# The last product of the first MLP with 512 moving columns for two units, and new orders of the engines' calls

### What does this kernel compute?

```python
# r, k, v, w: (4, 8, 768, 48); u: (8, 48)
for t in range(768):                                    # recurrence over the sequence
    y[t] = r[t] @ (state + (u * k[t]) v[t]^T)
    state = w[t][:, None] * state + k[t] v[t]^T
x = y as (3072 tokens, 384)
h = x @ w_in                                            # first MLP, 384 -> 1024
solu = h * softmax(h)
ln = (solu - mean(solu)) / sqrt(var(solu) + 1e-6) * g_ln
x = ln @ w_out                                          # 1024 -> 384: "narrow1"
x = relu(x @ w2_in) ** 2 @ w2_out                       # second MLP, 384 -> 2048 -> 384
```

### What was edited?

narrow1 is left out for even units from unit 2 on, and is made for two units at once in the odd ones, with 512 columns; units 0 and 1 keep one call each with 256. For this ln_hi and ln_lo hold 512 tokens instead of 256, the copies out of PSUM (take_narrow) take 512 columns, the counts of ynew_mm follow, hidden1 waits for ln_hi and ln_lo of the unit before, and y_high waits for each of its three parts by itself. The scratch of the dynamic DMAs in SBUF is set to 1024. All five tables get new positions; two of them stand here as samples.

```diff
+def narrowed(u):
+    return KD * (u + 1 if u < G else G + (u - 1) // G)
...
-        ln_hi, ln_lo = sb("ln_hi", [P, J1, TOK], F32R), sb("ln_lo", [P, J1, TOK], F32R)
+        ln_hi, ln_lo = sb("ln_hi", [P, J1, BLK], F32R), sb("ln_lo", [P, J1, BLK], F32R)
...
 def hidden1(u, t, f):
-                    wait(pe, ynew_ready, u * KD)
+                    wait(pe, ynew_ready, narrowed(u - 1))
+                    wait(pe, lnhi_ready, u * 4)
+                    wait(pe, lnlo_ready, u * 4)
...
 def narrow1(u, d):
-                    pe.wait_ge(ynew_ready, u * KD + 1)
-                rows = slice(d * P, (d + 1) * P)
+                    pe.wait_ge(ynew_ready, narrowed(u - 1) + 1)
+                rows, toks = slice(d * P, (d + 1) * P), y_columns(u)
...
-                    last = mm(flex[:, MLP1 + d % 2, 0:TOK], w[:, j, rows], x[:, j, :], start=n == 0, stop=n == len(terms) - 1)
+                    last = mm(flex[:, MLP1 + d % 2, toks], w[:, j, rows], x[:, j, toks], start=n == 0, stop=n == len(terms) - 1)
...
 def first_mlp(u, at, i):        # TensorE, and the same on ScalarE
-                for d in range(KD):
+                for d in range(KD if u < G or u % G else 0):
...
 def ln_high(u, t):              # ln_low likewise
+                toks = slice(u % G * TOK + t * TT, u % G * TOK + (t + 1) * TT)
...
-            def take_narrow(u, g, d):
-                s.wait_ge(ynew_mm, u * KD + d + 1)
+            def take_narrow(u, d):
+                s.wait_ge(ynew_mm, narrowed(u - 1) + d + 1)
...
-                a(y_new[:, d, g * TOK:(g + 1) * TOK], flex[:, MLP1 + d % 2, 0:TOK], ACT.Copy).then_inc(ynew_ready, 1)
+                a(y_new[:, d, y_columns(u)], flex[:, MLP1 + d % 2, y_columns(u)], ACT.Copy).then_inc(ynew_ready, 1)
...
 def y_high(n):
-                s.wait_ge(ynew_ready, (n + 1 if n < G else (n - 1 + G - 1) * G) * KD)
...
                 for d in range(KD):
+                    s.wait_ge(ynew_ready, n * KD + d + 1)
...
-    nc = bacc.Bacc("TRN2", target_bir_lowering=False, num_devices=1)
+    nc = bacc.Bacc("TRN2", target_bir_lowering=False, num_devices=1, dynamic_dma_scratch_size=1024)
...
 SP_AT, turn 0
-    {"load_w": 2, "load_odd": 5, "load_k": 3, "repack": 6, "load_r": 0, "load_v": 7, "load": {5: 1, 6: 4, 7: 8, 8: 9}},
+    {"load_w": 3, "load_odd": 1, "load_k": 0, "repack": 6, "load_r": 2, "load_v": 8, "load": {5: 4, 6: 5, 7: 7, 8: 9}},
 PE_AT, turn 1
-    {"level": ((1, 0), (4, 6), (10, 12), (11, 13), (15, 14), (16, 17)), "bonus": (5, 3), "k_natural": 19, "output": 22, "state": 26, "read_state": 21,
-     "hidden1": ((2, 7), (8, 9)), "ln": (18, 20), "narrow": (23, 24, 25)},
+    {"level": ((4, 1), (7, 3), (10, 11), (12, 13), (15, 14), (16, 17)), "bonus": (6, 2), "k_natural": 19, "output": 22, "state": 26, "read_state":
+     21, "hidden1": ((0, 5), (8, 9)), "ln": (18, 20), "narrow": (23, 24, 25)},
```

More of the change, by code:

```diff
@@ new lines @@
+    {"load_w": 0, "load_odd": 3, "load_k": 1, "repack": 5, "load_r": 2, "load_v": 8, "keep": {8: 6}, "load": {9: 4, 10: 7}},
+    {"load_w": 6, "load_odd": 13, "load_k": 8, "repack": 14, "load_r": 11, "load_v": 16, "keep": {9: 1, 10: 3, 11: 5, 12: 12, 14: 15, 13: 17},
+     "load": {11: 0, 12: 2, 13: 4, 14: 7, 15: 9, 16: 10}},
+    {"load_w": 11, "load_odd": 8, "load_k": 14, "repack": 19, "load_r": 21, "load_v": 20, "keep": {17: 2, 15: 3, 16: 6, 18: 9, 19: 10, 20: 15, 22:
+     17, 21: 18}, "load": {17: 0, 18: 1, 19: 4, 20: 5, 21: 7, 22: 12, 23: 13}, "load_w2": {16: 16}},
@@ new lines @@
+    {"load_w": 11, "load_odd": 9, "load_k": 7, "repack": 15, "load_r": 1, "load_v": 12, "keep": {23: 3}, "load_w2": {17: 0, 18: 2, 20: 4, 19: 5,
+     21: 6, 22: 8, 23: 10, 25: 13, 24: 14, 26: 16}},
+    {"load_w": 6, "load_odd": 9, "load_k": 4, "repack": 10, "load_r": 11, "load_v": 12, "store": 0, "load_w2": {4: 1, 3: 2, 5: 3, 6: 5, 7: 7, 8:
+     8, 9: 13, 10: 14}},
+    {"load_w": 1, "load_odd": 2, "load_k": 3, "repack": 9, "load_r": 10, "load_v": 11, "load_w2": {11: 0, 12: 4, 13: 5, 14: 6, 15: 7, 16: 8, 17:
+     12, 18: 13}},
@@ L63 @@
 ]
 PE_AT = [
-    {"level": ((3, 0), (4, 6), (5, 9), (8, 11), (10, 13), (12, 14)), "bonus": (2, 7), "k_natural": 15, "output": 16, "state": 17, "read_state": 1},
-    {"level": ((1, 0), (4, 6), (10, 12), (11, 13), (15, 14), (16, 17)), "bonus": (5, 3), "k_natural": 19, "output": 22, "state": 26, "read_state": 21,
-     "hidden1": ((2, 7), (8, 9)), "ln": (18, 20), "narrow": (23, 24, 25)},
-    {"level": ((4, 8), (10, 11), (16, 20), (17, 23), (21, 26), (22, 27)), "bonus": (3, 2), "k_natural": 31, "output": 34, "state": 37, "read_state":
-     33, "hidden1": ((1, 5), (14, 15)), "ln": (30, 35), "narrow": (38, 39, 40), "up": (0, 6, 9, 13, 19, 24, 28, 36), "down": (-1, 7, 12, 18, 25, 29,
-     32, 41)},
@@ L71 @@
[L71 to L82, removed]
+    {"level": ((4, 0), (5, 6), (7, 9), (8, 10), (11, 13), (12, 14)), "bonus": (3, 1), "k_natural": 15, "output": 16, "state": 17, "read_state": 2},
@@ new lines @@
+    {"level": ((4, 1), (7, 3), (10, 11), (12, 13), (15, 14), (16, 17)), "bonus": (6, 2), "k_natural": 19, "output": 22, "state": 26, "read_state":
+     21, "hidden1": ((0, 5), (8, 9)), "ln": (18, 20), "narrow": (23, 24, 25)},
+    {"level": ((5, 7), (11, 8), (16, 23), (17, 24), (21, 27), (22, 29)), "bonus": (6, 2), "k_natural": 32, "output": 35, "state": 38,
+     "read_state": 34, "hidden1": ((0, 4), (14, 15)), "ln": (30, 36), "narrow": (39, 40, 41), "up": (1, 3, 9, 13, 20, 25, 28, 37), "down": (18, 10,
+     12, 19, 26, 31, 33, 42)},
@@ new lines @@
+    {"level": ((5, 7), (9, 10), (12, 13), (16, 14), (23, 22), (26, 25)), "bonus": (6, 8), "k_natural": 31, "output": 35, "state": 38,
+     "read_state": 33, "hidden1": ((0, 3), (18, 21)), "ln": (34, 39), "narrow": (24, 15, 36), "up": (2, 4, 11, 19, 27, 30, 37, 40), "down": (1, 17,
+     20, 28, 29, 32, 41, 42)},
+    {"level": ((6, 4), (7, 5), (12, 14), (13, 15), (22, 21), (24, 23)), "bonus": (8, 3), "k_natural": 31, "output": 35, "state": 38, "read_state":
+     34, "hidden1": ((9, 10), (18, 19)), "ln": (30, 36), "narrow": (39, 40, 41), "up": (0, 2, 16, 20, 25, 28, 32, 37), "down": (1, 11, 17, 26, 27,
+     29, 33, 42)},
@@ new lines @@
+    {"level": ((4, 3), (6, 12), (13, 18), (17, 19), (25, 24), (26, 27)), "bonus": (8, 5), "k_natural": 34, "output": 38, "state": 41,
+     "read_state": 36, "hidden1": ((0, 11), (20, 21)), "ln": (28, 37), "narrow": (9, 7, 33), "up": (2, 10, 14, 22, 29, 31, 35, 39), "down": (1, 15,
+     16, 23, 30, 32, 40, 42)},
+    {"level": ((1, 0), (4, 7), (11, 12), (14, 13), (19, 20), (21, 22)), "bonus": (6, 5), "k_natural": 28, "output": 34, "state": 40, "read_state":
+     32, "hidden1": ((2, 8), (17, 18)), "ln": (29, 33), "narrow": (37, 38, 41), "up": (3, 9, 15, 23, 26, 30, 35, 39), "down": (10, 16, 24, 25, 27,
+     31, 36, 42)},
@@ L83 @@
 ]
 DVE_AT = [
[L85 to L101, removed]
@@ L102 @@
-    {"bonus": (2, 0), "carry": ((3, 1), (6, 5), (9, 8), (19, 13), (24, 18), (34, 30)), "w_products": 4, "scores": ((7, 10), (11, 12), (20, 17), (23,
-     21), (28, 29)), "output": 40, "state": 45, "x_low": 46, "max": (14, 26), "gate": (16, 31), "variance": (25, 35), "normalise": (32, 36), "ln_low":
-     (39, 41), "square": (15, 22, 27, 33, 37, 38, 42, 43), "y_low": 44},
+    {"bonus": (0, 2), "carry": ((1, 5), (4, 8), (7, 10), (12, 16), (18, 20), (13, 28)), "w_products": 3, "scores": ((11, 9), (14, 15), (21, 17),
+     (22, 19), (23, 24)), "output": 30, "state": 32, "x_low": 34, "piece": {0: 25, 1: 26, 2: 27, 3: 29, 4: 31, 5: 33}, "masks": 6},
@@ new lines @@
+    {"bonus": (1, 0), "carry": ((3, 2), (6, 5), (12, 8), (15, 13), (18, 22), (34, 32)), "w_products": 4, "scores": ((9, 11), (19, 20), (21, 26),
+     (23, 27), (25, 29)), "output": 37, "state": 41, "x_low": 39, "max": (10, 16), "gate": (17, 28), "variance": (24, 31), "normalise": (30, 33),
+     "ln_low": (35, 36), "y_low": 42, "piece": {6: 7, 7: 14, 8: 38, 9: 40}},
+    {"bonus": (1, 0), "carry": ((3, 2), (5, 6), (10, 11), (16, 18), (20, 25), (41, 39)), "w_products": 4, "scores": ((15, 21), (17, 29), (24, 31),
+     (26, 33), (32, 37)), "output": 46, "state": 48, "x_low": 49, "max": (8, 23), "gate": (14, 35), "variance": (27, 40), "normalise": (36, 43),
+     "ln_low": (44, 47), "square": (9, 12, 22, 30, 38, 42, 50, 51), "y_low": 52, "piece": {10: 7, 11: 13, 12: 19, 13: 28, 14: 34, 15: 45}},
@@ new lines @@
+    {"bonus": (0, 2), "carry": ((3, 4), (9, 7), (12, 10), (18, 21), (23, 25), (36, 41)), "w_products": 6, "scores": ((13, 14), (15, 16), (27, 28),
+     (31, 30), (34, 33)), "output": 47, "state": 52, "x_low": 51, "max": (8, 32), "gate": (19, 38), "variance": (26, 40), "normalise": (42, 43),
+     "ln_low": (48, 50), "square": (17, 22, 24, 35, 39, 46, 49, 53), "piece": {16: 1, 17: 5, 18: 11, 19: 20, 20: 29, 21: 37, 22: 44, 23: 45}},
+    {"bonus": (1, 0), "carry": ((3, 2), (6, 5), (10, 12), (16, 18), (21, 22), (26, 32)), "w_products": 4, "scores": ((8, 9), (11, 13), (19, 23),
```

(75 more changed lines are left out.)

### What did one profiled run look like?

How to read it: one execution, slowest core, us unless ns; L and a number is a source line. 1 busy time by engine, 2 the same in 40 slices (tenths; PEclk the granted TensorE clock), 3 DMA queues, 4 the chain that set the end, 5 groups by cost and what they waited for, 6 DMA issues and landing times.

```text
span 794.4 us, 25802 instructions
## 1 busy us (share of the span) xinstructions
PE 749.0 (94%) x10624; PEld 636.6 (80%) x10624; DVE 494.4 (62%) x1075; ACT 445.0 (56%) x967; POOL 155.4 (20%) x242
## 2 busy tenths in 40 slices
PE   2659999999899999999999999999999999999997
PEld 2549788789798888888788888788888889888886
DVE  6795986876558657647747646855745852543333
ACT  5786876765556746644745645664654762433322
POOL 5342140231311312211412220312320310000000
PEclk9988999999999999999999999999999999999999
DMA  6605725945443551742542443534254333344652
GB/s 178 215 23 197 255 73 198 340 175 204 176 144 124 200 204 50 234 144 89 200 153 100 166 173 127 194 116 144 98 197 145 120 122 126 119 159 142 213 189 93
DMA packets 34021, 125.54 MB, mean 158 GB/s; under 512 B 5104, under 2 KB 10608, under 8 KB 33904
## 3 DMA queue, kind: packets, MB, share of 16 engines
q1 hardware_dynamic: 33264, 123.13, 44.2%
q10 hardware_dynamic: 640, 0.75, 0.3%
HBM read 105.39 MB, written 17.30 MB: 154 GB/s over the span
## 4 chain that ended last, share of the span: by engine, by line
PE 76%; DMA 7%; DVE 7%; issue 4%; ACT 3%; SPq 3%; DVEq 0%; ACTq 0%
PE hid L667 23%; PE acc L684 22%; PE flex L648 11%; PE flex L617 8%; PE flex L547 4%; DMA w<-split_w 3%; PE flex L631 2%; PE flex L587 1%; PE flex L574 1%; DMA split_w<-w 1%; PE flex L562 1%; DVE r_t L839 1%; ACT r_right L1056 1%; SPq L405 1%; DVE ruk L779 1%
## 5 line engine op out<-in xcount | busy, mean ns | idle before, releaser
L667 PE MATMUL hid<-y_hi,w 128*128 128x512 f32 (+1 forms) x624 | 202.5, 382 | 4.9 <-DMA w<-split_w 3.6
L684 PE MATMUL acc<-g_hi,w 128*128 128x512 f32 (+1 forms) x624 | 200.1, 380 | 2.0 <-DVE g_lo L928 1.5
L1291 POOL TENSOR_TENSOR k_t<-k_t,w_up 128x256 f32<-128x256 f32 x120 | 85.6, 728 | 297.3 <-PE flex L547 254.2
L924 DVE TENSOR_TENSOR act<-act 128x512 f32<-128x512 f32 (+1 forms) x104 | 69.4, 667 | 114.9 <-ACT g_hi L1056 114.7
L667 PEld LDWEIGHTS hid<-y_hi,w 128*128 128x128 f32 x624 | 115.2, 188 | 28.6 <-DMA w<-split_w 4.9
L684 PEld LDWEIGHTS acc<-g_hi,w 128*128 128x128 f32 x624 | 115.2, 189 | 24.2 <-issue 2.2
L1056 ACT ACTIVATE r_right<-r_t 64x256 f32<-64x256 f32 x240 | 100.1, 417 | 35.1 <-DVE r_t L839 31.7
L684 PE MATMUL acc<-g_lo,w 128*128 128x512 f32 (+1 forms) x312 | 116.8, 374 | 0.0
L667 PE MATMUL hid<-y_lo,w 128*128 128x512 f32 (+1 forms) x312 | 116.7, 374 | 0.0
L1056 ACT ACTIVATE act<-hid 128x512 f32<-128x512 f32 (+1 forms) x104 | 58.6, 564 | 100.4 <-PE hid L667 99.9
L648 PE MATMUL flex<-ln_hi,out_hi 128*128 128x256 f32 x288 | 82.0, 285 | 0.5 <-DVE ln_lo L908 0.5
(11 more groups left out here) (114 smaller groups left out, 1198.6 us busy)
## 6 DMA issues: line engine op xcount, KB each, us to landing
w<-split_w SPq DMA_DIRECT2D x88, 768.0 KB, 4.5
split_w<-w SPq DMA_DIRECT2D x16, 768.0 KB, 5.9
r_t<-in_rT SPq DMA_DIRECT2D x11, 512.0 KB, 5.6
w_t<-in_wT SPq DMA_DIRECT2D x11, 512.0 KB, 5.0
...
```

Source lines behind the costliest of these rows:

```text
L667: last = mm(hid[:, cols], w2[:, step % RING, w, k * P:(k + 1) * P], y[:, k, cols], start=n == 0, stop=n == len(terms) - 1)
L684: last = mm(acc[:, d, cols], w2[:, step % RING, w, rows], gx[:, step % 2, cols], start=j == 0 and n == 0, stop=j == final and n == 2, skip ...
L924: e.tensor_tensor(act[:, step % 2, cols], act[:, step % 2, cols], act[:, step % 2, cols], ALU.mult).then_inc(g_ready, 1)
L1291: e.tensor_tensor(halves(k_t[K_BUF[l + 1]][:, half(h)], l)[:, :, 0, :], left, right_w, ALU.mult).then_inc(k_ready[h], 1)
```

### How fast was the old version?

| what | before |
|---|---|
| median of three runs | 795.85 us |
| the profiled execution: its own time, its span | 796.15 us, 794.4 us |
| mean granted clock of TensorE | 0.991 |
| TensorE matmuls busy | 749.0 us, 94% of the span |
| TensorE weight loads busy | 636.6 us, 80% |
| VectorE / ScalarE / GpSimd busy | 494.4 / 445.0 / 155.4 us |
| mean DMA rate | 158 GB/s |
| chain that ended last, TensorE's share | 76% |
| of it: up (L667), down (L684), narrow1 (L648) | 23%, 22%, 11% |

### What was predicted before the run?

The prediction took TensorE to bound the kernel: 795.85 us before, less 4.7 us for the wide narrow1 and 0.3 us net for the new orders, gave 790.9 us. The range was 785.5 to 797.0 us in eight cases of ten.

### What happened to the run time?

The kernel now needs 0.73% more time.

The kernel after takes 801.08 us (median of five runs, 798.25 to 804.1) against 795.85 us before (five runs, 792.48 to 797.01): a ratio of 1.0073, with a 95% interval of 1.0037 to 1.011. The change makes the kernel 5.2 us slower. The forecast was 790.9 us, with a range up to 797.0 us.

A forecast was written before the change was run, and what follows sets the result against it.

The forecast's parts named there:

- What bounds the kernel: Middle of the kernel: TensorE sets the time, busy 49.91 of the 50 us from 300 us on, idle mainly at the start.
- The price of the wide form: narrow1 in units 2 to 11: 72 matmuls of 512 columns cost 16.32 us against 17.26, saving 0.94 us a pair, 4.7 in all.
- The reordering removes no work ... the new orders can give perhaps 1 us: Outside the start: TensorE idles little and waits 3.6 us for second-MLP weights, so new orders give perhaps 1 us.
- The term for the new orders: Whole kernel: a net gain of 0.3 us, from perhaps 1 us outside the start and a microsecond or two either way there.
- The way to the other side: 16.3 us narrow1 block or hidden1 first at the start starves VectorE and ScalarE; a 9.38 us stall reopens, giving 800.5 us.
- The chance of slower: Whole kernel: chance 0.10 that the change makes it slower by over 0.5%.

### Why was the prediction wrong?

The forecast was 4.7 us from the wide form of narrow1, 0.3 us from the rest, 790.9 us in all. The kernel takes 801.08 us, 5.2 us more than before.

**The main cause.** TensorE runs out of code while data fill the DMA. In the kernel after, TensorE stops in the middle of runs of 64 small matmuls for 3.75, 2.38 and 3.02 us between 113 and 199 us, and for 1.36 and 0.74 us later, 11.3 us in all against 1.1 us before. Each stop ends 1.3 to 1.6 us after a 16384-byte packet of code has landed. Around the first, data took 95.8% of the DMA engines for 7 us, and no packet of code came. Behind each of the three stops between 113 and 199 us the granted clock is lower (0.51 to 0.57 of full speed over some 4 us), which costs 1.7 us of work apiece. The burst at the first stop comes from the new order of the sync engine's calls: from 105 to 116 us 2.88 MB move instead of 1.36 MB. With nearly all of the second MLP's weight traffic left out these stops shrank to 2.6 us in all, and the kernel after fell from 801.1 to 785.6 us; the kernel before, with the same left out, fell from 794.7 to 786.2 us, and the two can no longer be told apart.

**What bounds the kernel: right.** TensorE sets the time in the middle, with 49.31 of 50 us busy from 300 us on.

**The price of the wide form: right, and hardly a gain in the end.** The forecast was 0.227 us for each wide matmul, 0.94 us for each pair of units and 4.7 us in all. The trace has 0.230 us for each, and over the whole execution TensorE is busy with narrow1 for 101.34 us instead of 106.69 us: 1.07 us a pair, 5.4 us in all. With the weight traffic out the later blocks of after are 1.03 us shorter each than those of before. With the traffic in they are 0.2 us shorter, since stops and waits of 0.6 to 1.4 us take the rest.

**"The reordering removes no work ... the new orders can give perhaps 1 us": the step that failed.** It took the idle time of the kernel before as given and asked only how much of it the orders could save. They could also add some; the forecast allowed for that only at the very start, with a microsecond or two either way, and took 0.3 us of gain. Between 100 and 200 us TensorE's idle time went from 3.1 to 12.3 us. The new orders alone, with narrow1 for each unit and all else as before, took 809.3 us, 13.6 us more than the kernel before timed beside it, with long stops of 3.74, 2.13 and 2.95 us. Putting the old orders back in the first three turns only moved the stops (1.47, 3.60 and 2.75 us) and gave 798.8 us, so the orders of these turns are not the whole cause. The term for the new orders, a gain of 0.3 us, should have been a loss: in the two traces 10.2 us of stops and 3.5 us of lower clock.

**What the orders were for: not seen.** The forecast treated the two parts of the change as independent. They are not: the wide narrow1 with all the old orders took 821.8 us, 26 us more than before. The narrow1 of the even unit had stood for 8.8 us between two units' attention and covered the work of VectorE and ScalarE that the next levels wait for. Taken out, it leaves a hole, and a block becomes 7.7 us longer. Waits for VectorE and ScalarE are the smaller part of that, 6.4 us in three blocks; stops on late code are 9.8 us, and the lower clock costs 7.9 us. With the new orders three blocks take 369.9 us, as before (369.8 us): they close that hole, and this is what they gain.

**The way to the other side: right in size by luck, wrong in mechanism.** A stall like that of 50 to 100 us was to open once more and give 800.5 us. The time is near that, but the two causes named, the block of 16.3 us in one piece and hidden1 put first at the start, are not what happened: in the first 100 us TensorE idles 31.9 us, before 32.6 us, and behind the block there is no large wait. (One reading was off as well: the first 50 us before have 23.22 us of idle time, not 22.97; nothing rests on it.) The chance of slower was set at 0.10, too low for a kernel with new orders on every engine.

**What stays open.** Whether a stop comes from where the ends of the code blocks fall in TensorE's stream or from the burst of loads was not separated by a run. The traces point to the burst for the first: TensorE reaches the point where it stops at 113.5 us, in the kernel before at 113.2 us, but the packet lands 5.2 us later. At the second, TensorE also went through its last block of 256 instructions in 1.2 us, where before it took 5.5 us over the same count, so both may play a part. The 8.5 us that before gains without the traffic were only partly traced, and its short stops (3.3 us in all) were not fewer without it, so this traffic accounts for the long stops and not for every one. One execution of each kernel was traced.
